# A fused attention, wave mixing and expert attention kernel: a new order of the steps inside an attention slot, masks behind both heads' scores, and the loop over the batches written out

**Profile.** The page is one execution under the profiler, slowest core; times in us unless marked ns, Lnnn a source line. Parts: engine busy times, 40 slices in busy tenths (PEclk is TensorE's granted clock), DMA queues, the critical chain, the costliest instruction groups (busy, mean ns, idle before and its releaser), DMA issues.

```text
span 805.7 us, 13113 instructions
## 1 busy us (share of the span) xinstructions
PE 662.0 (82%) x4469; PEld 535.7 (66%) x4469; DVE 368.5 (46%) x858; ACT 267.8 (33%) x791; POOL 125.9 (16%) x132
## 2 busy tenths in 40 slices
PE   3766798779888888787889879878888788997987
PEld 2654697768555588777655569767755558985654
DVE  2562755346546423355644633344554553334353
ACT  3461542453222441253421253044422145121222
POOL 1212330012201150012111133001120113100111
PEclk9695999999579998799866999889966899998769
DMA  7402044100000104200000011410000010000001
GB/s 237 116 18 78 11 99 99 31 16 16 1 1 0 53 9 109 50 4 20 8 1 1 27 34 35 94 31 15 18 1 0 1 40 21 1 1 1 1 1 59
DMA packets 73433, 27.33 MB, mean 34 GB/s; under 512 B 68624, under 2 KB 68624, under 8 KB 73360
## 3 DMA queue, kind: packets, MB, share of 16 engines
q1 hardware_dynamic: 70992, 22.70, 11.3%
q10 hardware_dynamic: 2368, 3.70, 1.2%
HBM read 21.67 MB, written 4.72 MB: 33 GB/s over the span
## 4 chain that ended last, share of the span: by engine, by line
PE 57%; issue 18%; DVE 10%; ACT 7%; POOL 4%; SPq 1%; DMA 1%; POOLq 0%; ACTq 0%; DVEq 0%
PE acc L1056 27%; PE wide L1056 11%; PE wide L1135 8%; PE turned L1170 4%; ACT probs L710 3%; POOL probs L648 2%; DVE xt L899 2%; PE turned L1155 2%; DVE probs L872 1%; ACT probs L718 1%; PE wide L1140 1%; DMA raw_k<-in_k 1%; PE wide L1116 1%; POOL probs L657 1%; DVE absf L914 1%
## 5 line engine op out<-in xcount | busy, mean ns | idle before, releaser
L727 ACT ACTIVATE pt<-turned 128x288 f32<-128x288 f32 (+5 forms) x72 | 30.8, 439 | 189.3 <-PE turned L1170 126.8
L1135 PE MATMUL wide<-k,q 64*128 64x128 f32 (+5 forms) x192 | 84.2, 592 | 0.6 <-DVE k L985 0.6
L1170 PE MATMUL turned<-ident,probs 128*128 128x128 f32 (+2 forms) x240 | 43.3, 324 | 41.6 <-DVE probs L872 26.4
L657 POOL TENSOR_TENSOR probs<-probs,weight 128x128 f32<-128x128 f32 (+4 forms) x40 | 31.5, 804 | 252.8 <-DVE weight L879 252.8
L840 DVE TENSOR_REDUCE nmax<-wide 128x1 f32<-128x128 f32 (+4 forms) x80 | 39.5, 537 | 56.8 <-PE wide L1140 56.7
L1170 PEld LDWEIGHTS turned<-ident,probs 128*128 128x128 f32 (+2 forms) x240 | 30.7, 172 | 50.6 <-DVE probs L872 24.5
L710 ACT ACTIVATE probs<-wide,nmax 96x128 f32<-96x128 f32 (+1 forms) x176 | 61.6, 379 | 5.7 <-DVE nmax L835 5.6
L1056 PE MATMUL wide<-w_tok_hi,z_hi 128*128 128x288 f32 x216 | 48.7, 307 | 11.1 <-POOL z_lo L673 11.1
L718 ACT ACTIVATE probs<-wide,nmax 128x128 f32<-128x128 f32 (+4 forms) x80 | 44.6, 573 | 26.0 <-DVE nmax L840 22.0
L666 POOL TENSOR_TENSOR xu_lo<-xt,xu_hi 128x576 fp32r<-128x576 f32 x16 | 22.5, 1403 | 162.3 <-ACT xu_hi L734 162.3
L1056 PE MATMUL wide<-w_tok_hi,z_lo 128*128 128x288 f32 x216 | 47.7, 303 | 0.0
(11 more groups left out here) (163 smaller groups left out, 1566.9 us busy)
## 6 DMA issues: line engine op xcount, KB each, us to landing
raw_q<-in_q SPq DMA_DIRECT2D x32, 128.0 KB, 2.4
raw_k<-in_k SPq DMA_DIRECT2D x32, 128.0 KB, 2.4
out<-o_sb SPq DMA_DIRECT2D x16, 256.0 KB, 2.0
raw_v<-in_v SPq DMA_DIRECT2D x64, 31.5 KB
raw_v<-in_v SPq DMA_DIRECT2D x16, 120.0 KB
raw_r<-in_moe_w_tok_r ACTq DMA_DIRECT2D x1, 1152.0 KB, 8.7
stage<-in_moe_w_theta ACTq DMA_DIRECT2D x2, 512.0 KB, 5.3
raw_i<-in_moe_w_tok_i ACTq DMA_DIRECT2D x1, 1024.0 KB, 10.5
```

The lines of the kernel that those rows point to most:

```text
L657: ins = g.tensor_tensor(pr, pr, weight[0:rows, j:j + 1].broadcast_to([rows, t0 + rows]), ALU.mult)
L727: ins = a.activation(dst, src, ACT.Copy)
L1135: mm(wide[slot][0:rows, at0 + a0:at0 + a1], q3[hd, pr, t0:t0 + rows], k3[hd, pr, a0:a1], start=True, stop=True)
L1170: ins = nc.tensor.transpose(turned[slot][0:k, x:x + rows], probs[0:rows, hh, at0:at0 + k], ident[0:rows, 0:rows])
```

**Old kernel.**

| | us |
|---|---|
| median of 3 runs | 807.71 (800.57 to 808.68) |
| the profiled execution | 807.49 |
| its span, first to last instruction | 805.7 |
| PE busy | 662.0 |
| mean granted clock of TensorE | 0.86 of full speed |

**Computes.**

```python
scores = scale * np.matmul(q, k.transpose(0, 1, 3, 2))
mask_local = (rel >= 0) & (rel < stride)            # rel = pos_q - pos_k, stride = 32
mask_strided = (rel >= 0) & (pos[None, :] % stride == pos[:, None] % stride)
attn = softmax(np.where(masks, scores, -1e9))
x = np.matmul(attn, v)
```

```python
theta = x @ w_theta
zr, zi = x * np.cos(theta), x * np.sin(theta)
u = x + einsum('ts,bsd->btd', w_tok_r, zr) + einsum('ts,bsd->btd', w_tok_i, zi)
x = u + np.maximum(u @ w_ch, 0.0)
```

```python
for e in range(4):
    q, k, v = x @ wq[e], x @ wk[e], x @ wv[e]
    a = softmax(causal(scale * q @ k.T))
    out += weight_of_expert[e] * (a @ v @ wo[e])
```

**Patch.**

1. **Order in a slot.** The new order for an s3 unit behind is: turn 0 behind, scores, maximum 0, maximum 1, exp 0, filler 0, turn 1 behind, norm 0, filler 1, exp 1, values behind, filler 2, norm 1, filler 3. For an s1 unit behind it is: turn 0, scores, maximum 0, turn 1, maximum 1, exp 0, filler 0, values behind, prep of the next unit, norm 0, filler 1, tail of the next unit, exp 1, filler 2, norm 1, xu, filler 3. The maxima are steps of their own now, the tails of prep are a step `tail` of their own, and so are the split of xt (`xu`), of x2 (`x2hi`) and of the products (`split`).
2. **Fillers.** They are dealt out anew (FILL, FILL_LAST). The gate and the second pair's k move into the first s3 slot, v 0 to 3 into the third, theta 4 a slot earlier, out steps later; products 0 and 1 and split 0 go between the last out steps. `at` moves to a part of its zone that split 0 doesn't write. In PROLOGUE prep no longer stands last.
3. **Masks.** In s3, PE does the scores of both heads for a tile, then both masks.
4. **The loop.** BODY is emitted three times in a row on every engine; `enter`, `leave` and `totals` of `Counts` go, and waits are on constants.

```diff
-def attention_steps(units, before, fill, last_prep=False):
+def attention_steps(units, before, fill):
     for i in range(len(units) + 1):
         ahead = units[i] if i < len(units) else None
         behind = units[i - 1] if i else None
+        nxt = units[i + 1] if i + 1 < len(units) else None
+        first = bool(behind) and behind[0] == "s1"
         if behind:
             steps.append(("turn",) + behind + (0,))
         if ahead:
-            steps.append(("scores",) + ahead)
-        if behind:
+            steps += [("scores",) + ahead, ("max",) + ahead + (0,)]
+        if first:
             steps.append(("turn",) + behind + (1,))
+        if ahead:
+            steps += [("max",) + ahead + (1,), ("exp",) + ahead + (0,)]
         steps += gap[0]
+        if first:
+            steps.append(("values",) + behind)
+        elif behind:
+            steps.append(("turn",) + behind + (1,))
+        if nxt and nxt[0] == "s1":
+            steps.append(("prep",) + nxt)
         if ahead:
-            steps.append(("exp",) + ahead + (0,))
-        if not last_prep:
-            steps += prep
+            steps.append(("norm",) + ahead + (0,))
         steps += gap[1]
+        if nxt and nxt[0] == "s1":
+            steps.append(("tail",) + nxt)
         if ahead:
-            steps += [("norm",) + ahead + (0,), ("exp",) + ahead + (1,)]
-        if behind:
+            steps.append(("exp",) + ahead + (1,))
+        if behind and not first:
             steps.append(("values",) + behind)
         steps += gap[2]
         if ahead:
             steps.append(("norm",) + ahead + (1,))
-        if last_prep:
-            steps += prep
+        if first:
+            steps.append(("xu", behind[1]))
+        steps += gap[3]
...
-WAVE = [("products", 0), ("trig", 2), ("products", 1), ("wave", 0), ("trig", 3), ("products", 2), ("wave", 1),
-        ("trig", 4), ("products", 3), ("wave", 2), ("products", 4), ("wave", 3), ("wave", 4), ("mix", KC - 1)]
+WAVE = [("trig", 2), ("split", 1), ("products", 2), ("wave", 0), ("split", 2), ("trig", 3), ("products", 3), ("wave", 1),
+        ("split", 3), ("trig", 4), ("products", 4), ("split", 4), ("wave", 2), ("wave", 3), ("wave", 4),
+        ("mix", KC - 1)]
...
 FILL = [
-    [channel(1), channel(2), channel(3)],
-    [halves("qk", 0), halves("qk", 2)[:1], halves("qk", 2)[1:]],
-    [halves("qk", 1), halves("qk", 3)[:1], halves("qk", 3)[1:]],
-    [v_of(0, 1), v_of(2, 3), v_of(4) + [("gate",)]],
-    [[], [], []],
-    [theta(0), [], []],
-    [theta(1), [], []],
-    [theta(2), [], []],
-    [theta(3), [], out_of(0)],
-    [out_of(1), [], out_of(2)],
-    [theta(4), [("trig", 0)], out_of(3) + [("trig", 1)] + out_of(4)],
+    [channel(1), channel(2), x2(1) + halves("channel", 3)[:1], halves("channel", 3)[1:] + x2(2) + x2(3)],
+    [halves("qk", 0)[:1], halves("qk", 0)[1:], halves("qk", 2)[:1], halves("qk", 2)[1:]],
+    [v_of(0), v_of(1), v_of(2), v_of(3)],
+    [v_of(4), [], halves("qk", 1)[:1], halves("qk", 1)[1:]],
+    [[("gate",)], halves("qk", 3)[:1], halves("qk", 3)[1:]],
+    [theta(0)],
+    [theta(1)],
+    [theta(2)],
+    [theta(3)],
+    [theta(4), [], out_of(0)],
+    [out_of(1), [], [("trig", 0), ("products", 0)] + out_of(2),
+     [("trig", 1), ("products", 1), ("split", 0)] + out_of(3, 4)],
 ]
-BODY = [("load",)] + attention_steps(S1_UNITS + S3_UNITS, PREP + channel(0), FILL) + WAVE
+BODY = [("load",)] + attention_steps(S1_UNITS + S3_UNITS, PREP[:1] + channel(0) + PREP[1:] + x2(0), FILL) + WAVE
 FILL_LAST = [
-    [v_of(0, 1, 2), v_of(3, 4) + [("gate",)], []],
+    [v_of(0, 1, 2, 3, 4) + [("gate",)]],
...
-            with eng.Fori(0, B - 1) as i:
-                c.enter(i)
-                run(BODY, i + 1)
-            c.leave(B - 1)
+            for r in range(1, B):
+                run(BODY, r)
             run(EPILOGUE, B)
...
-                elif kind == "prep" and step[2] < 2:
-                    wait_full(sp, "turned", uses[2])
+                elif kind == "tail" and step[2] < 2:
+                    wait_full(sp, "turned", uses[0])
                     load_qk(r, step[2] + 2)
...
                             for hh, slot in enumerate(slots):
                                 hd = slice(hh * HD, (hh + 1) * HD)
                                 mm(wide[slot][0:rows, at0 + a0:at0 + a1], q3[hd, pr, t0:t0 + rows], k3[hd, pr, a0:a1],
                                    start=True, stop=True)
-                                if a1 == n:
-
-                                    part = slice(0, P) if rows == P else hd
-                                    ins = mm(wide[slot][0:rows, at0 + t0:at0 + n], ident_b[part, part],
-                                             mask_c[part, part], start=False, stop=True, skip_group_check=True)
-                                    if m == GROUPS[step[2]][-1][0]:
-                                        ins.then_inc(full["wide"][slot], 1)
+                        for hh, slot in enumerate(slots):
+                            part = slice(0, P) if rows == P else slice(hh * HD, (hh + 1) * HD)
+                            ins = mm(wide[slot][0:rows, at0 + t0:at0 + n], ident_b[part, part],
+                                     mask_c[part, part], start=False, stop=True, skip_group_check=True)
+                            if m == GROUPS[step[2]][-1][0]:
+                                ins.then_inc(full["wide"][slot], 1)
```

More of the change, by code:

```diff
@@ L117, in v_of, with channel, x2 @@
     return [("v", m) for m in ms]
-def channel(*os):
-    return [x for o in os for x in halves("channel", o) + [("x2lo", o)]]
+def channel(o):
+    return halves("channel", o)
+def x2(o):
+    return [("x2hi", o), ("x2lo", o)]
 PIECES_LATER = {("wave", 0): (2, 3), ("wave", 1): (4, 5), ("wave", 3): (6, 7), ("wave", 4): (8,)}
-SETUP = [[[], [], [("piece", 0)]], [[], [("piece", 1)], [("wtok", ch) for ch in range(0, 2)]],
-         [[], [], [("wtok", ch) for ch in range(2, 6)]], [[], [], [("wtok", ch) for ch in range(6, ZC_N)]]]
@@ L127 @@
-PROLOGUE = attention_steps(S1_UNITS, PREP, SETUP, last_prep=True) + [("weights", 2)] \
-    + theta(0) + [("trig", 0)] + theta(1) + [("trig", 1)] + theta(2, 3, 4) \
+SETUP = [[[], [], [], [("piece", 0)]], [[], [("piece", 1)], [], [("wtok", ch) for ch in range(0, 2)]],
+         [[], [], [], [("wtok", ch) for ch in range(2, 6)]], [[], [], [], [("wtok", ch) for ch in range(6, ZC_N)]]]
+PROLOGUE = PREP + attention_steps(S1_UNITS, [], SETUP) + [("weights", 2)] \
+    + theta(0) + [("trig", 0), ("products", 0)] + theta(1) + [("trig", 1), ("products", 1)] + theta(2) + [("split", 0)] \
+    + theta(3, 4) \
@@ L151 @@
     [[], [], []],
-    [out_of(0), [], out_of(1)],
+    [[], out_of(0), out_of(1)],
     [out_of(2), [], out_of(3, 4)],
 ]
-EPILOGUE = attention_steps(S3_BY_PAIR, channel(0, 1, 2, 3) + halves("qk", 0, 2), FILL_LAST)
+EPILOGUE = attention_steps(S3_BY_PAIR, [x for o in range(KC) for x in channel(o) + x2(o)] + halves("qk", 0, 2), FILL_LAST)
 GATE_OPS = 12
@@ L163, in psum_uses @@
     if k in ("prep", "turn", "values"):
-        n = {"prep": 3, "turn": 2, "values": 2}[k] if step[1] == "s1" else 2 if (k, step[2]) == ("turn", 0) else 1
+        n = {"prep": 2, "turn": 2, "values": 2}[k] if step[1] == "s1" else 2 if (k, step[2]) == ("turn", 0) else 1
         return ["turned"] * n
@@ L221, in __init__ @@
     def __init__(self):
-        self.now, self.base, self.turn = {}, {}, {k: 0 for k in PLACES}
+        self.now, self.turn = {}, {k: 0 for k in PLACES}
     def take(self, step):
@@ L400, in at_of @@
         def at_of(r):
-            return [xu[0][:, 2 * x:2 * x + 2, :] for x in range(2)] if isinstance(r, int) and r == B else at
+            return [xu[0][:, 2 * x:2 * x + 2, :] for x in range(2)] if r == B else at
         def group_tokens(g):
@@ L563, in emit @@
                     load_v(r, step[2] + 2)
-                elif step == ("theta", 0) and isinstance(r, int):
+                elif step == ("theta", 0) and r == 0:
                     sp.wait_ge(s["xl"], c.at("xl"))
@@ L659, in emit @@
                     ins.then_inc(s["probs_pool"], 1)
-                elif kind == "values" and step[1] == "s1":
-                    p = step[2]
-                    wait_read(pool, "turned", uses[0])
-                    wait_read(pool, "turned", uses[1])
+                elif kind == "xu":
+                    p = step[1]
                     pool.wait_ge(s["xh"], c.at("xh", 1))
@@ L667, in emit @@
                         .then_inc(s["xl"], 1)
-                elif kind == "products":
+                elif kind == "split":
                     m = step[1]
@@ L1084, in emit @@
                         ins.then_inc(full["turned"][slot], 1)
-                    slot = free("turned", 2)
+                    note["prep"] = uses
+                elif kind == "tail":
+                    p = step[2]
+                    slot = free("turned", 0)
                     own()
@@ L1250, in emit @@
                     ins.then_inc(full["turned"][slot], 1)
```

(3 more changed lines are left out.)

140 lines of the change are left out of this document (64 added, 76 removed).

**Outcome.** Faster: a run takes 14.8% less time than it did.

The changed kernel takes 686.65 us (median of 4 runs, 683.87 to 687.12) against 808.19 before (800.57 to 813.65): a ratio of 0.852, 95% interval 0.845 to 0.858, so 15% faster and 21 us below the 708 forecast.

What follows compares the result with a forecast made beforehand. PE, partly at the lower clock, plus a chain through the other engines' in-order queues was taken as the bound; passes 76.8, jumps 10.6, start 2.5 and last part 10 saved 99.9 us, giving 708, range 682 to 752.

Steps and rivals of the forecast that it cites:

- stage B: Second attention with theta and out steps in each pass: 85.5 us, forecast 8.8 shorter, to 76.7.
- last part: The last half batch, 103.3 us: 10 saved (4 to 13), 8 from score units and 2 from slots without filler.
- Stage A: First attention with channel, qk and v matmuls in each pass: 15.5 us saved beside the jump's price, to 56.
- The loop: Writing the loop out removes two jumps back, each costing 5.3 us with the clock it costs: 10.6 saved.
- Rival 4: First attention of pass 2 was longer for its loads, not the jump: 10.6 us come back, 718; chance 0.03.
- Rival 5: Slower: three passes of straight code must be fetched, stopping engine queues; 840 us at 25 stops; chance 0.03.
- Scores and masks: Second attention: both heads' scores overlap with masks behind, a pair costing what one costs; 8 us a batch (0 to 11).
- Rival 3: Second attention: the two heads' scores don't overlap, so 32 us come back, 740; chance 0.05.
- The gate's 3 us: Gate's small VectorE ops, moved ahead of values' copies and norm 0 in second attention's first slot, lose 3 (0 to 3.6).
- rival 1: Waits move instead of going: prep waits for xt copies, norm 0 for second maximum and turn copy; 749 us, chance 0.20.
- rival 2: Clock stays up in the second attention, another 7 us in each of 3.5 batches: 683 us; chance 0.12.
- Stage C and start-up: Mixing, 31.7 us a pass, saves 1.3 by the clock; start-up with batch 0's first half saves 2.5 (0 to 5).

Runs made afterwards that it cites:

- e6: Kernel before the change with only the tails of prep made a step of their own behind norm 0, loop kept: 777.38 us, ratio 0.965.
- e10: Changed kernel with the second pair's two k halves back in the last slot of the first attention: 695.28 us, ratio 0.862.
- e12: Changed kernel with prep and tail at the end of the first attention's slots, in the passes only: 691.59 us, ratio 0.855.
- e1: Kernel before the change with only the loop written out, BODY emitted three times: 798.98 us, ratio 0.990.
- e3: Changed kernel with only the hardware loop put back: 685.51 us, ratio 0.850 to the kernel before.
- e7: Changed kernel with theta's three VectorE instructions as a step behind the copy of turn 1 and norm 0: 654.92 us, ratio 0.813.
- e5: Changed kernel with each tail right behind its prep again in the first attention's slots: 686.84 us, ratio 0.852.
- e2: Kernel before the change with only the two masks moved behind both heads' scores: 764.32 us, ratio 0.946.

**Why the prediction was right, and where it wasn't.**

The direction, the size and the range (682 to 752) hold, and the largest part, stage B, came out to 0.3 us. The 21 us that it fell short lie in these terms, against the profiled execution's span of 684.4:

| part | forecast | measured | difference |
|---|---|---|---|
| A, three passes | 168 | 153.1 | -14.9 |
| B, three passes | 230.1 | 229.3 | -0.8 |
| C, three passes | 91.2 | 88.2 | -3.0 |
| start-up | 124.4 | 126.4 | +2.0 |
| last part | 93.3 | 87.4 | -5.9 |

(The forecast column sums to 707, 1 more than the sum in the text, which I had made from savings. By it the span came out 22.6 shorter.)

**Stage A** is the mis-sized term. I left 3 of the 13 us of idle time a batch ("prep waits for VectorE's copies of xt") and 2 of the clock's 5. Prep's wait on xt is 1.4 us in six times over the whole span, 0.5 in a pass, and the clock went to 1.00. With both terms at their upper bounds and the 2.8 of the k halves A would have been 50.4; it is 51.05. One reading was off: I spread the 32.4 us of tail waits evenly, 8.1 a batch, but 10.0 of them lie in pass 1 and 9.7 in pass 2. Another 2.9 and 3.9 were PE's waits on GpSimd's probabilities, which I didn't name. So nearly all of the 13 us were two waits, and the new order ended both.

The split of the tail, to which I gave the gain, is only one way to it. It saves 28 us in the old order and nothing measurable in the new one, where exp 0, q copy and norm already stand in an order that serves. Two steps that remove the same wait don't add. Of the 23.8 us that A gained on average, 11.0 come with the split alone (e6, nearly all of the jump's price among them), 3.2 with the k halves (e10) and 2.9 with prep's place (e12). By these prices, some of the old and some of the new order, about 7 us are left that no run takes apart. In e6 PE still waits in a pass 2.0 to 2.4 us for GpSimd's probabilities and 3.7 for VectorE's copies of k, and both are gone in the new order; the second turn's earlier place and the fillers dealt out in smaller pieces weren't tried alone.

**The loop.** The size, 5.3 a jump, was nearly right for the old kernel (4.5), but it was the wrong thing to add, because I took the jump and the tail's wait for two separate terms. The clock fell where both stood together (0.73 and 0.78 in the first 6.6 us behind the two jumps) and stayed at 1.00 with either gone (e1, e3, e6). With the tail out of the way the jump costs 0.2 to 1.35. Rival 4, that the jump wasn't the cause, is wrong in the old order. Rival 5, straight code that has to be fetched, shows in nothing: A is 51.04 to 51.06 in three passes and C is busy 29.41 of 29.41.

**Scores and masks.** 8 us a batch and 3 for the clock were forecast for B; alone in the old kernel they bring 11.0, in the new order their removal costs 5.2. Rival 3 is out: group 0 takes 2.6 us (619.38 to 622.0) where under 3 was asked. In the last part I took 8 for them; it was 8 to 11.7 in the old order (by which execution of the old last part is taken) and 14.0 in the new one, which can be most of its error. Its clock rose from 0.79 to 0.91, which I had counted as nothing there.

**Rest of B.** The k halves cost nothing, as forecast. The wait for z went, as forecast (2.4 a pass rather than 2.8). The gate's 3 us don't exist in the new kernel, since the k halves lie over them (e10). One sentence was wrong: the second maximum and the copy of the second turn "now precede norm 0, while that turn leaves the path on PE in front of theta: 0.6 against 0.5 to 1.1 us, so about nothing". I named what is queued behind VectorE's wait for theta (copy, norm 0, turn) but not who waits for the copy next: `values`, 2.1 to 2.4 us in a slot with theta. In this, rival 1 (waits move) came true in B: PE's idle time there is no smaller than before, 16.6 for 14.9, and 9.9 us a batch hung on those three instructions (e7). But gains that I had put low stand beside it: the clock in B went from 0.80 to 0.91, which goes towards rival 2. My terms add up to 8.2 us less busy time and 0.6 less idle time (8 and 3 gained, 2.8 of k halves moved in; 2.8 and 2.8 of idle filled or gone, 5 added). Pass 1 shows 11.7 less busy time and 1.7 more idle time. That B was hit so closely is therefore luck in part: two errors of 2 to 4 us cancelled.

**Stage C and start-up.** C is 29.4 at a clock of 1.00; I had taken 1.3 of the 2.3 that were to be had. Start-up was 126.4 instead of 124.4, against 126.9 in the profiled execution of before. That one was a short one: the four kernels with the old order have 127.0 to 135.0, mean 131.6.

**The signs asked for.** Prep directly behind mixing in all passes, A equal in all, tail waits under 5 (2.0), scores together and no z wait: all are there. Stage lengths 51, 76 and 29.4 for 56, 77 and 30.5. Of the signs of a wrong theory, the clock in B below 0.75 did not come (it is 0.91). The first, PE's waits on VectorE past 46 us, came in effect though not by name: I had listed xt and probabilities, and these fell, but with the 35 to 40 in front of `values` they are 46 to 50. The last, many idles without a releaser, seems to be there in the same 21 waits, but they have nothing to do with straight code: with the loop back (e3) they are there as well, and 18 of them, 35.3 us, are put down to VectorE's copy.

What stays open: start-up differs by up to 8 us between profiled executions with the same order, so nothing of its 2.5 us could be tested. Some 7 us of A's gain aren't taken apart. Why B is 1.6 to 2.0 shorter in e5 and e12, which change only A, wasn't looked into.

**What to carry to other kernels.**

When an instruction is moved, ask not only what is queued behind it but who reads the result of each of those, and when: the wait was now in front of `values`, and some 30 us hung on three instructions in the wrong step. An idle of the bound engine that the profile puts down to "issue" should be laid beside the timeline of the engine that makes its input. Prices measured in one order aren't additive in another: the tail (28 us or 0), the loop (8 or 0) and the masks (44 or some 30) were all worth more in the old order. For tail and loop the runs show why: they shared the same pair of waits. Add such prices only after asking whether two of them end the same wait.

**What the runs showed of the hardware.**

Matmuls with 64 rows of two heads, whose inputs lie in different halves of the partitions, ran beside each other when they were issued one after the other, and not with a mask matmul of 128 rows (bf16, 128x128) between them: 84.2 us for 192 matmuls with the mask between, 43.3 without. The last token tile of 64 tokens has masks of 64 rows in the same places, and there nothing changed: its 64x64 scores are busy for 2.3 us in both kernels, though head 0's mask is written between them in the kernel before. So in these runs it was the 128 rows and not the mask as such. The Trainium skill (TensorE: Matmul & The Clock Gate, Part 3: Packing small matmuls) says that tiles in different row groups overlap; the rows agree for scores issued side by side.

The granted clock did not follow PE's idle time alone. With the masks moved in the old order, PE's idle time in B grew from 14.9 to 17.9 us, and the clock rose from 0.80 to 0.91. With the masks moved back in the new order, idle time in the second attention of the last batch fell from 15.8 to 13.5, and the clock fell from 0.91 to 0.78; in B of pass 1 it fell only from 0.91 to 0.88. Why, no run here tells.

At a jump back PE's weight loads stood idle for 1.57 to 2.28 us (eight jumps, in the kernel before, e2, e3 and e6). The stage behind it was 0.2 to 1.35 us longer where the clock of its first 6.6 us stayed at 1.00, and 4.5 longer where another wait of some 1 us followed the transposes and the clock of the first 6.6 us was 0.73 or 0.78.
